# Order of the second and third tile in the first half step, one weight half on another engine, and the place of the state additions in the second half step

**Profile.** How to read it: one execution, slowest core, us unless ns; L and a number is a source line. 1 busy time by engine, 2 the same in 40 slices (tenths; PEclk the granted TensorE clock), 3 DMA queues, 4 the chain that set the end, 5 groups by cost and what they waited for, 6 DMA issues and landing times.

```text
span 842.5 us, 15516 instructions
## 1 busy us (share of the span) xinstructions
PE 823.8 (98%) x5446; PEld 758.9 (90%) x5446; DVE 578.0 (69%) x1078; ACT 428.1 (51%) x933; POOL 249.5 (30%) x276
## 2 busy tenths in 40 slices
PE   5899999999999999999999999999999999999998
PEld 5799998888888888888888888899999999999998
DVE  7787776877687767776874477676664655665554
ACT  4887775444554444445444456554343534334333
POOL 7896573444244325441442133200000000000000
PEclk9899999999999999999999999999999999999999
DMA  9742333322141204220312002210111010100001
GB/s 259 223 129 72 100 76 71 91 57 57 32 120 57 57 29 123 58 56 30 94 67 75 4 37 72 95 57 1 39 39 38 39 39 37 37 33 4 1 39 38
DMA packets 13778, 54.48 MB, mean 65 GB/s; under 512 B 1968, under 2 KB 2480, under 8 KB 13712
## 3 DMA queue, kind: packets, MB, share of 16 engines
q1 hardware_dynamic: 12992, 49.70, 20.7%
q0 software_dynamic: 720, 3.93, 1.2%
HBM read 44.19 MB, written 9.44 MB: 64 GB/s over the span
## 4 chain that ended last, share of the span: by engine, by line
PE 89%; POOL 5%; issue 3%; ACT 2%; DVE 1%; DMA 0%; POOLq 0%; DVEq 0%; ACTq 0%
PE h_ps L1286 6%; PE h_ps L1288 6%; PE h_ps L1287 6%; PE acc_pair L1286 5%; PE acc_pair L1288 5%; PE acc_pair L1287 5%; PE h_ps L1392 4%; PE score L1392 4%; PE h_ps L1394 4%; PE h_ps L1393 4%; PE score L1394 4%; PE score L1393 4%; PE acc_last L1286 3%; PE acc_last L1288 2%; PE acc_last L1287 2%
## 5 line engine op out<-in xcount | busy, mean ns | idle before, releaser
L463 POOL TENSOR_TENSOR work<-work 128x512 f32<-128x512 f32 (+1 forms) x91 | 120.7, 1327 | 279.8 <-DVE work L993 260.8
L634 ACT ACTIVATE work<-work 128x512 f32<-128x512 f32 (+1 forms) x112 | 63.7, 569 | 135.8 <-POOL work L463 123.7
L1286 PE MATMUL h_ps<-x_hi,w_hi 128*128 128x512 f32 (+1 forms) x282 | 111.4, 395 | 1.3 <-DVE x_lo L928 1.2
L979 DVE TENSOR_TENSOR work<-work,h_ps 128x512 f32<-128x512 f32 (+1 forms) x94 | 58.6, 623 | 69.5 <-ACT work L634 67.3
L1288 PE MATMUL h_ps<-x_lo,w_hi 128*128 128x512 f32 (+1 forms) x282 | 104.3, 370 | 0.0
L1287 PE MATMUL h_ps<-x_hi,w_lo 128*128 128x512 f32 (+1 forms) x282 | 103.6, 367 | 0.0
L870 DVE RECIPROCAL inv_decay<-decay 112x128 f32<-112x128 f32 x96 | 89.6, 941 | 0.5
L641 ACT ACTIVATE g_hi<-work 128x512 fp32r<-128x512 f32 (+1 forms) x112 | 63.5, 567 | 42.9 <-DVE work L979 41.4
L1286 PE MATMUL acc_pair<-g_hi,w_hi 128*128 128x512 f32 (+1 forms) x224 | 82.4, 368 | 2.7 <-POOL g_lo L471 2.2
L1288 PE MATMUL acc_pair<-g_lo,w_hi 128*128 128x512 f32 (+1 forms) x224 | 80.8, 361 | 0.0
L1287 PE MATMUL acc_pair<-g_hi,w_lo 128*128 128x512 f32 (+1 forms) x224 | 80.8, 361 | 0.0
(11 more groups left out here) (232 smaller groups left out, 2402.6 us busy)
## 6 DMA issues: line engine op xcount, KB each, us to landing
v_all<-val SPq DMA_DIRECT2D x24, 576.0 KB, 3.7
raw<-qka SPq DMA_DIRECT2D x46, 291.0 KB, 4.8
block_out<-x SPq DMA_DIRECT2D x6, 768.0 KB, 6.0
x_in<-block_out SPq DMA_DIRECT2D x6, 768.0 KB, 4.4
raw<-wb SPq DMA_DIRECT2D x12, 384.0 KB, 3.3
out<-raw POOLq DMA_DIRECT2D x5, 768.0 KB, 3.5
stage_own<-wa SPq DMA_DIRECT2D x6, 384.0 KB, 6.9
x<-wa SPq DMA_DIRECT2D x6, 384.0 KB, 6.3
```

The costliest lines, as they stand in the source:

```text
L463: nc.gpsimd.tensor_tensor(frac[:, cols], turns[:, cols], whole[:, cols], ALU.subtract).then_inc(S["frac_done"], 1)
L634: nc.scalar.activation(cosine[:, cols], frac[:, cols], ACT.Sin, scale=-TURN if half and t < POOL_FRAC else TURN).then_inc(S["cos_done"], 1)
L979: nc.vector.tensor_tensor(gated[:, cols], cosine[:, cols], h, ALU.mult).then_inc(S["g_done"], 1)
L1286: mm(ps, w_hi[:, w_at], xh, start=first, stop=False, skip_group_check=shared)
```

**Timings so far.**

| what | before |
|---|---|
| median time | 844.81 us (844.21 to 844.87) |
| profiled execution, its own time | 844.22 us |
| span of the profiled execution | 842.5 us |
| TensorE matmul busy | 823.8 us, 98% of the span |
| VectorE / ScalarE / POOL busy | 578.0 / 428.1 / 249.5 us |
| 20 to 40 us: busy TensorE / VectorE / ScalarE / POOL, mean granted clock | 16.59 / 14.40 / 16.93 / 17.15 us, 0.83 |
| 40 to 60 us: the same | 19.86 / 17.42 / 17.04 / 18.59 us, 1.00 |
| 60 to 80 us: the same | 19.62 / 15.36 / 14.06 / 13.85 us, 1.00 |
| 80 to 100 us: the same | 18.98 / 15.05 / 16.39 / 12.02 us, 1.00 |

**Reference program.**

```python
for t in range(S):
    state = alpha[:, :, t, :, None] * state + np.einsum('bhd,bhe->bhde', k[:, :, t], v[:, :, t])
    y[:, :, t] = np.einsum('bhd,bhde->bhe', q[:, :, t], state)
x = y.transpose(0, 2, 1, 3).reshape(B * S, H * D)      # 3072 x 384
h = x @ moe_w_in                                        # 384 x 2048
x = (h * np.cos(h)) @ moe_w_out                         # 2048 x 384
h = np.maximum(np.maximum(x @ w1, x @ w2), x @ w3)      # 384 x 768 each
out = h @ w_out                                         # 768 x 384
```

**Modification.** In the first half step ScalarE rounds the second and third tile's g_hi after the same tile's cosine and weight copy, instead of in the next tile, and takes the weight tiles 5, 6 and 7 one per tile; the key copy of pair 2 comes ahead of the third tile's cosine. The low half of weight tile 5 goes from POOL to VectorE, at the second tile; POOL makes two of the three parts of weight tile 6 before the third tile's g_lo and one after. Ahead of the first half step, two x_low and mask steps change places. In the second half step VectorE adds the new state ahead of x_low, and in the second tile makes the next mask product and a second state addition ahead of the reciprocal.

```diff
--- before.py
+++ after.py
@@ -46,8 +46,8 @@
 POOL_FRAC = TILES1
 XHI = PAIRS - 1 + KT
 HTOK = TOK // 2
-VECTOR_LOW = range(8, 12)
-POOL_LOW = (*range(8), *range(12, TILES1))
+VECTOR_LOW = 5, 8, 9, 10, 11
+POOL_LOW = tuple(k for k in range(TILES1) if k not in VECTOR_LOW)
 FIRST_UNITS = UNITS // 2
 SCORE_AT = dict(zip((4, 5, 6, 7, 9, 10, 12, 13), range(FIRST_UNITS, UNITS)))
 OUTPUT_AT = dict(zip((5, 6, 7, 8, 10, 11, 13, 14), range(FIRST_UNITS, UNITS)))
@@ -486,18 +486,23 @@
             low_weights(3)
             mul_inverse(0, 2, slice(0, 2), "qk_part")
             low_weights(4, (0,))
-            POOL_LOW_AT = {1: 5, 2: 6, 3: 7, 7: 12, 8: 13, 10: 14, 11: 15}
+            POOL_LOW_AT = {3: 7, 7: 12, 8: 13, 10: 14, 11: 15}
             for i in range(TILES1):
                 if i in (4, 9):
                     mul_decay(*{4: (0, 3), 9: (1, 0)}[i])
                 if i in (6, 12):
                     mul_inverse(*{6: (0, 3), 12: (1, 0)}[i])
+                if i == 2:
+                    pool.wait_ge(S["scan_done"], 4)
+                    low_weights(6, (0, 1))
                 g_low(i)
+                if i == 2:
+                    low_weights(6, (2,))
                 if i == 0:
                     low_weights(4, (1, 2))
                     mul_inverse(0, 2, slice(2, BATCH))
-                if i in (1, 11):
-                    pool.wait_ge(S["scan_done"], {1: 4, 11: 6}[i])
+                if i == 11:
+                    pool.wait_ge(S["scan_done"], 6)
                 if i in POOL_LOW_AT:
                     low_weights(POOL_LOW_AT[i])
 
@@ -673,16 +678,16 @@
                 if i == 1:
                     g_high(0, True)
                 rounded(i)
-                if i > 1:
+                if i > 3:
                     g_high(i - 1, True)
-                if i in (8, 14):
-                    split_keys(*{8: (0, 3), 14: (1, 0)}[i])
+                if i in (2, 8, 14):
+                    split_keys(*{2: (0, 2), 8: (0, 3), 14: (1, 0)}[i])
                 cosines(i, True)
-                if i == 1:
-                    high_weights(5)
-                if i == 2:
-                    split_keys(0, 2)
-                if 0 < i and 5 + i < TILES1:
+                if i in (1, 2, 3):
+                    high_weights(4 + i)
+                if i in (1, 2):
+                    g_high(i, True)
+                if 2 < i and 5 + i < TILES1:
                     high_weights(5 + i)
             g_high(TILES1 - 1, True)
             first_state(UNITS - 1)
@@ -961,10 +966,9 @@
                 inverse(0, 1, b, 0)
             mask_scores(0, 2)
             inverse(0, 1, 3, 0)
-            for u in range(3, 7):
+            for u in range(3, FIRST_UNITS):
                 mask_scores(0, u)
             x_low0(0)
-            mask_scores(0, 7)
             scan(0, 2)
             x_low0(1)
             inverse(0, 2, 0, 0)
@@ -1008,7 +1012,7 @@
             ahead0 = {**{i: (0, 2, 2 + i) for i in range(2)}, **{i + 3: (0, 3, i) for i in range(4)},
                       **{i + 8: (1, 0, i) for i in range(4)}, **{i + 13: (1, 1, i) for i in range(3)}}
             scan0 = {2: (0, 3), 8: (1, 0), 11: (1, 1)}
-            low0 = {5: (8,), 6: (9,), 7: (10, 11)}
+            low0 = {1: (5,), 5: (8,), 6: (9,), 7: (10, 11)}
             for i in range(TILES1):
                 if i == 9:
                     x_low0(2)
@@ -1101,15 +1105,20 @@
                     ahead = attend and (g < PAIRS or prepare_next)
 
                     if half:
+                        if i and i != 2:
+                            new_state(c + 1, i - 1)
                         if i and i % BATCH == 0:
                             x_low(c + 1, i // BATCH - 1, 1 - s)
                         if i:
-                            new_state(c + 1, i - 1)
                             gate(t - 1, half)
                         if b == 0:
                             scan(*nxt[0:2])
+                        if i == 1:
+                            mask_scores(c + 1, 2)
+                            new_state(c + 1, 1)
                         if i < UNITS - 1:
                             inverse(*nxt, (s + 1 + g // PAIRS) % 2)
+                        if i < UNITS - 1 and i != 1:
                             mask_scores(c + 1, i + 1)
                         continue
                     if not attend and i not in (1, TILES1 - 1):
```

**Outcome.** About level: a run takes 0.21% less time than it did.

The kernel after the change takes 842.79 us (median of 12 runs, 842.19 to 843.69), beside 844.83 us for the kernel before (12 runs, 843.97 to 845.20). The ratio is 0.9979, with a 95% interval of 0.9970 to 0.9988: about 1.8 us faster by the ratio, 2.0 us by the medians. The prediction said 843.2 us.

What follows compares the result with a forecast made beforehand. The prediction took TensorE, busy 98% of the span, to bound the kernel. It counted 0.6 us net from the first half step and 1.0 us from the second: 844.8 - 1.6 = 843.2 us, range 841.2 to 845.6 us.

Steps and rivals of the forecast that it cites:

- the term of 1.0 us: Second half step: state additions go ahead of low rows and reciprocals, giving back TensorE's two 0.5 us waits; counted 1.0 us.
- the second tile's low half would end no earlier: First half step: VectorE's new subtract falls on POOL's products, the scan still follows; stands against up to 3.4 us.
- an advance at 34 us would be waited away later: First half step: an advance won at 34 us is mostly waited away at 45 us, at the fifth tile's low half.
- the mean granted clock of 0.83 from 20 to 40 us: First half step: part of this stretch runs at the lower clock level, costing some 1.5 us more, an estimate.
- this point moves little: Fifth tile's low half, ending at 45.4 us behind a 2.09 us product, hardly moves; ScalarE does the same weight copies before.
- the 0.6 us: First half step: the net gain counted, out of up to 3.4 us, after the two things against it.
- The slower side that the prediction named: Sixth weight tile rounded later, low halves about 1.5 us later, TensorE waits, clock falls: about 846 us; slower chance 0.18.

**Why the prediction came out, and which of its steps missed.**

**The main cause.** The change makes the kernel about 2 us faster (842.79 us beside 844.83 us), and roughly half comes from each half step. In the second, VectorE adds a new state before work that can wait, so TensorE no longer waits for it, twice 0.5 us. In the first, POOL's product q_dec no longer collides with a subtract of VectorE near 42.7 us, so POOL is 0.55 us ahead until 68 us, and TensorE doesn't wait for a low half at 73 us; this is read from the traces, where it is 0.53 us, as no kernel takes away the collision alone. With the second half step's part alone the kernel took 843.98 us beside 844.77 us (ratio 0.9988, interval 0.9979 to 0.9997); with the first half step's parts alone 843.92 us beside 845.06 us (0.9986, interval 0.9977 to 0.9995). The whole change has 0.9979.

**The second half step: as forecast.** The prediction counted all of the 1.0 us of waits for states that the profile lists. TensorE needs the previous state addition before it can start the next unit's score. In the second tile VectorE made it behind a reciprocal of 0.95 us, and in the fifth behind low rows, which waited 1.56 us for ScalarE. The fifth tile in VectorE's timeline, the kernel before:

```profile
87.83 0.69 DVE L906 TENSOR_TENSOR x_lo<-y_ps,x_hi 96x512 fp32r<-96x512 f32 x1 [1.56 <-ACT x_hi L545]
88.44 0.43 DVE L901 TENSOR_TENSOR state<-score,state_mid 48x48 f32<-48x48 f32 x2
```

Then TensorE's score that waited for it, in the same kernel, and in the kernel after a later part of that score and the output behind it:

```profile
89.01 0.46 PE L1250 MATMUL score<-q_dec,k_split 112*128 112x128 f32 x2 [0.52 <-DVE state L901]
```

```profile
87.45 0.33 PE L1260 MATMUL score<-q_dec,k_split 112*128 112x64 f32 x2
...
88.04 0.43 PE L1274 MATMUL y_ps<-scores,v_all 128*96 128x128 f32 x2 [0.16 <-issue]
```

The score now runs before the low rows are made. With this part alone TensorE gained 0.91 us over these tiles and the kernel 1.0 us: the term of 1.0 us held, and it persists to the end, as TensorE is busy 736.40 of the 740 us from 100 to 840 us in the kernel after. The same order without the change in the second tile gave 0.75 us in the trace and 844.43 us beside 845.06 us, which by itself is within the noise.

**The first half step: no gain from the stall, as forecast.** The stall is TensorE's wait of 1.86 us near 34 us for the low half of the second tile. The prediction said that the second tile's low half would end no earlier, since VectorE's new subtract falls on POOL's products and the scan comes right behind. It did: the product took 1.18 us, the g_lo 1.67 us, and the wait was 1.79 us (1.86 before). It also said that an advance at 34 us would be waited away later. One kernel shows this directly: with the scan moved off the g_lo, the g_lo took 0.72 us and the wait fell to 0.84 us, but TensorE waited 1.74 us at 39.9 us, and the kernel took 843.61 us (ratio to before 0.9984, against 0.9979 for the change). In the kernel with one mask product moved, TensorE was 1.60 us ahead at 40.6 us and 0.23 us behind at 47.5 us, but there a clash that VectorE lost had a part in it. (The high half was ready 1.6 us earlier, 30.95 us and not 32.54 us, where the prediction had 1.3 us.)

**The low clock.** The prediction put the mean granted clock of 0.83 from 20 to 40 us down to the stall. Half of the shortfall lies ahead of it: before, the granted clock was 0.57 from 24 to 28 us and 0.57 from 34 to 38 us, and 1.00 between and behind, so much of both stretches ran at the lower level of 1.2 GHz (1.00 is 2.4 GHz). In the profiled execution after, only the second stretch is left (0.58). The mean over a whole execution follows how much ran low: it is 0.996 in that trace of before, 0.998 in that of after, and 1.000 in the one with the mask product moved, which has neither. Of 54 timed executions of the kernel before, the 27 at 0.998 or more took 844.76 us in the mean and the 27 below it 844.96 us (medians 844.85 and 844.86 us). Of the 12 of the kernel after, the seven at 0.998 or more took 842.19 to 842.92 us (mean 842.52) and the five at 0.995 or 0.996 took 843.02 to 843.69 us (mean 843.26). So before the change the low clock went with 0.2 us in the mean and nothing in the median, and after it an execution with more of it is 0.7 us longer. The stall's own stretch still costs nothing that shows: the four executions after at 1.000 took 842.64 us in the mean, the three at 0.998 842.36 us. No trace was kept of an execution after with the clock at 0.996, so how the 0.7 us arises stays open.

**The step that missed: "this point moves little", and with it the 0.6 us.** The prediction held that the fifth tile's low half, and with it the stretch around 45 us, would stay, as it comes behind a product of 2.09 us, and counted 0.6 us as what is left of the advance at 34 us. TensorE did stay: its accumulation of the fifth tile starts at 45.52 us, and at 45.48 us before. The helpers moved, by way of the clash there. Before, POOL's product q_dec took 2.09 us beside VectorE's subtract of a weight half; after, it is done in 0.65 us, and VectorE's next product g, which had waited for POOL, starts 0.55 us earlier. VectorE's timeline before, then after:

```profile
45.56 0.42 DVE L979 TENSOR_TENSOR work<-work,h_ps 128x256 f32<-128x256 f32 x1 [1.31 <-POOL g_lo L471]
```

```profile
45.01 0.42 DVE L983 TENSOR_TENSOR work<-work,h_ps 128x256 f32<-128x256 f32 x1
```

The clash is missed because VectorE comes late to it. The change puts two weight copies of ScalarE (at 36.60 and 37.33 us) behind the fourth tile's cosine, where there was one (36.67 us). So the fourth tile's high half ends at 39.15 us and not at 38.49 us, VectorE reaches its subtract at 43.31 us and not at 42.65 us, and by then POOL's product, which starts as before, is done. The same delay makes TensorE wait for a state copy of ScalarE, which it did not do before:

```profile
43.28 0.46 PE L1259 MATMUL score<-q_dec,k_split 112*128 112x128 f32 x2 [0.47 <-ACT state L569]
```

POOL stays about 0.55 us ahead until 68 us, while TensorE, which is full from 47.5 to 67 us, shows no advance, and ScalarE, which waits for TensorE, is level again at 67.0 us (0.05 us). The advance is cashed at the end of the half step, where ScalarE's key copy waits for POOL. ScalarE's timeline before, its key copy and the high halves that feed the second half step:

```profile
68.19 1.27 ACT L588 ACTIVATE k_split<-k_dec 64x512 f32<-64x512 f32 x2 [0.71 <-POOL k_dec L446]
...
70.20 1.17 ACT L579 ACTIVATE x_hi<-y_ps 32x256 fp32r<-32x256 f32 x3
```

The same after:

```profile
67.61 1.27 ACT L593 ACTIVATE k_split<-k_dec 64x512 f32<-64x512 f32 x2 [0.18 <-POOL k_dec L446]
...
69.61 1.17 ACT L584 ACTIVATE x_hi<-y_ps 32x256 fp32r<-32x256 f32 x3
```

The next g_hi follows in ScalarE's order, then its g_lo on POOL, and then TensorE accumulates the fifteenth tile: before with a wait, after without one. TensorE's timeline before, then after:

```profile
73.34 0.38 PE L1286 MATMUL acc_pair<-g_hi,w_hi 128*128 128x256 f32 x1 [0.32 <-POOL g_lo L471]
```

```profile
72.76 0.39 PE L1295 MATMUL acc_pair<-g_hi,w_hi 128*128 128x256 f32 x1
```

The traces of the other kernels bear this out. Set beside the trace of before, TensorE's increment at 75.9 us is earlier or later by the same time as VectorE's product at 45.56 us, to within 0.03 us, in six of the seven other kernels: from 0.55 and 0.58 us earlier (the kernel after) to 1.13 and 1.11 us later (the second half step's part alone). The seventh, with the scan moved, has TensorE 0.87 us later than before at 47.5 us and full from there on.

The 0.6 us counted for this half step thus was near the 0.53 us of the traces by luck: it came by another way than the one it was argued with. It is below the 1.2 us that the timing of its parts alone gives (0.4 to 1.9 us by its interval). Neither part shows a gain alone: the new tile order by itself gave a ratio of 0.9995 and the moved mask product 0.9994, both with intervals that include 1, and the prediction had not priced the mask product at all.

**What stays open.** The clash near 42.7 us can go either way. In one execution of the kernel before POOL lost 1.4 us; in another, of a kernel that is the same up to there, VectorE's subtract took 2.87 us, and TensorE was 0.93 us behind at 47.5 us. If the slower outcome is common before and rare after, where the subtract comes 0.66 us later, it would fill the gap between the traces (0.5 us) and the times (1.2 us) of the first half step; no run counts how often each occurs.

The slower side that the prediction named, low halves 1.5 us later behind the sixth weight tile, did not come: the third g_lo ends at 37.03 us, and ended at 37.14 us before. What did come later is ScalarE's high half of the fourth tile, by 0.66 us, and TensorE paid 0.47 us of waiting for that at 43.28 us.

**What to carry to other kernels.**

Where the bound engine waits for a small instruction, look at what stands ahead of that instruction on its own engine; moving it ahead of work that is not yet needed or still waiting gave 0.91 us for two waits listed with 1.0 us. A stall early in a stretch that other engines set can be worth nothing: follow the advance to the next point where the engines meet before counting it, and count there. An advance of helper engines that the full engine hides can still pay, at the next place where it waits for them. And when a change shifts one engine by half a microsecond, look for instructions of VectorE and POOL that start together, before and after: meeting or missing was worth more here than the wait that the change aimed at.

**What the runs showed of the hardware.**

In these traces VectorE's instructions with two inputs in SBUF and POOL's do not share time, and either side can be held. POOL's g_lo took 1.67 us beside a scan and 0.72 us with the scan moved. VectorE's subtract of 128x768 took 0.90 us where POOL was held (2.09 us for a product of 0.65 us) and 2.85 and 2.87 us where POOL was not. The Trainium skill, "SBUF — State Buffer", section "Who interferes with whom", says that a VectorE instruction with two SBUF inputs contends with a POOL instruction that reads SBUF, that the lock is exclusive, and that the order of issue decides who blocks. The traces agree with the exclusion. The listed starts do not tell who is held: POOL's product that took 2.09 us is listed 0.70 us ahead of the subtract, and POOL's product ahead of the 2.87 us case only 0.07 us. The wait can also be longer than one instruction: in the 2.87 us case the subtract's start is listed at 42.65 us and its end at 45.52 us, 0.81 us after POOL's last of three back-to-back instructions ended at 44.71 us, so it reads as passed over between them.

The granted clock does not follow from the length of a wait alone. Behind a wait of 1.86 us it was 0.57 from 34 to 38 us in the kernel before, and 1.00 in the kernel with the moved mask product, also behind 1.86 us. Both had a granted clock of 1.00 from 28 to 34 us; TensorE was busy 4.48 of these 6 us in the first and 4.02 us in the second: the one that had been busier fell.
